# A fused scan and two-layer MLP kernel: ScalarE's ramps placed ahead of g's high halves in the first tile, and chunk 4's decayed state moved

## The diff under test

Two things are moved. ScalarE issues the ramps of steps 2 to 15 one place earlier: that of step 2 right behind that of step 1, and that of step m + 1 ahead of g's high half of step m. The product that adds the decayed state of chunk 3 goes from the end of the ramp-up to behind the scores of chunk 4; VectorE's decay of the state that this makes goes from ahead of w_lo(2) to behind the gate and the mask of step 0. With them the bank of h of step 1 becomes O_BANK in place of O_BANK + 2, h of step 1 waits for the first tile's x parts in place of the decay, and o of step 0 waits for the decay.

```diff
-SPARE_BANK = O_BANK + 2
+SPARE_BANK = O_BANK
...
                 if m == 1 and s is sem:
-                    pe.wait_ge(s["u0"], decayed(FIRST))
+                    pe.wait_ge(s["xlo"], FIRST - 1)
...
             if m == 0:
                 pe.wait_ge(s["ar"], 2)
+                if s is sem:
+                    pe.wait_ge(sem["u0"], decayed(FIRST))
...
             if slots is not None:
                 pe_scores(pe, FIRST)
+                pe_kv1(pe, FIRST - 1)
             pe_h(pe, s, 1)
...
         def act_mlp(act, s, urgent=None, later=None):
             for m in range(STEPS):
-                act_ramp(act, s, m)
+                if not 2 <= m < FT:
+                    act_ramp(act, s, m)
+                if m == 1:
+                    act_ramp(act, s, 2)
...
                 if later is not None and m < FT:
                     later(act, m)
+                if 2 <= m < FT - 1:
+                    act_ramp(act, s, m + 1)
                 if m < FT:
                     act_g_hi(act, s, m)
...
         def dve_urgent(dve, m):
             if m in STEP_MASK:
                 dve_mask(dve, STEP_MASK[m])
+            if m == 0:
+                dve_state_decay(dve, FIRST, 0)
...
             w_lo(dve, sem, 1)
-            dve_state_decay(dve, FIRST, 0)
             w_lo(dve, sem, 2)
...
             pe_pick(pe, 3, range(KT))
-            pe_kv1(pe, 3)
             pe_mlp(pe, sem, pe_slots, pe_flag)
```

## The program it belongs to

```python
for t in range(S):                       # B, H, S, D = 4, 8, 768, 48
    state = alpha[:, :, t, :, None] * state + einsum('bhd,bhe->bhde', k[:, :, t], v[:, :, t])
    y[:, :, t] = einsum('bhd,bhde->bhe', q[:, :, t], state)
x = y.transpose(0, 2, 1, 3).reshape(3072, 384)
h = x @ moe_w_in                         # 384 -> 2048
g = where(h >= 1, h, where(h <= -1, 0, (h + 1) ** 2 / 4))
x = g @ moe_w_out                        # 2048 -> 384
h = x @ moe2_w_in
out = (h * cos(h)) @ moe2_w_out
```

## The kernel as it stood

| | before |
|---|---|
| median of 3 runs | 882.89 us |
| profiled execution, its time / its span | 882.88 / 881.1 us |
| busy PE / DVE / ACT | 871.0 / 607.6 / 415.8 us |
| granted TensorE clock, share of full speed | 0.998 |
| chain that ended last | PE 96%, DVE 2%, issue 1% |
| 25 to 50 us: PE / DVE / ACT busy | 23.94 / 22.73 / 16.17 us |
| 50 to 60 us: PE / DVE / ACT busy | 8.48 / 9.80 / 5.55 us |
| 60 to 70 us: PE / DVE / ACT busy | 10.00 / 9.86 / 6.47 us |
| 90 to 100 us: PE / DVE / ACT busy | 10.00 / 9.90 / 5.92 us |
| 120 to 200 us: PE / DVE / ACT busy | 80.00 / 61.27 / 35.42 us |

### Profiler output for the unedited kernel

One profiled execution on the slowest core, in us unless ns is written; L12 is line 12 of the kernel. 1 busy time (PEld: TensorE's weight loads), 2 busy tenths in 40 slices (PEclk: granted clock), 3 DMA queues, 4 the chain that ended last, 5 costly groups with the idle time before them and its releaser, 6 DMA issues.

```text
span 881.1 us, 16061 instructions
## 1 busy us (share of the span) xinstructions
PE 871.0 (99%) x6528; PEld 712.0 (81%) x6528; DVE 607.6 (69%) x993; ACT 415.8 (47%) x739; POOL 0.8 (0%) x10
## 2 busy tenths in 40 slices
PE   8999999999999999999999999999999999999997
PEld 7777888888888888878888888888888888888886
DVE  8899987677777777745677865556556565565653
ACT  5655544344435334433455644544544544544543
POOL 0000000000000000000000000000000000000000
PEclk9999999999999999999999999999999999999999
DMA  6754332225123221301443301101001001000001
GB/s 189 217 172 149 119 113 77 76 61 172 41 78 119 72 79 49 109 2 36 161 163 107 144 1 72 37 1 72 36 1 73 36 0 73 36 1 0 36 1 39
DMA packets 31343, 66.53 MB, mean 76 GB/s; under 512 B 3232, under 2 KB 18080, under 8 KB 29728
## 3 DMA queue, kind: packets, MB, share of 16 engines
q1 hardware_dynamic: 30992, 65.39, 22.6%
q10 hardware_dynamic: 272, 0.05, 0.0%
HBM read 47.35 MB, written 18.09 MB: 74 GB/s over the span
## 4 chain that ended last, share of the span: by engine, by line
PE 96%; DVE 2%; issue 1%; DMA 0%; ACT 0%; SPq 0%; ACTq 0%; DVEq 0%
PE ps L555 45%; PE ps L514 44%; PE ps L352 2%; PE ps L441 2%; PE ps L393 1%; PE ps L426 1%; PE ps L248 1%; DMA raw_sb<-raw 0%; DVE dec_sb L314 0%; DVE dec_sb L301 0%; PE ps L404 0%; DVE w_hl L503 0%; DVE h_sb L570 0%; DVE kx_sb L310 0%; DVE am_sb L366 0%
## 5 line engine op out<-in xcount | busy, mean ns | idle before, releaser
L555 PE MATMUL ps<-g_hl,w_hl 128*128 128x512 f32 x1728 | 428.6, 392 | 0.0
L514 PE MATMUL ps<-x_hl,w_hl 128*128 128x512 f32 x1728 | 423.5, 390 | 2.5 <-ACT a_sb L566 2.2
L514 PEld LDWEIGHTS ps<-x_hl,w_hl 128*128 128x128 f32 x1728 | 323.8, 188 | 72.0 <-DVE w_hl L503 2.5
L555 PEld LDWEIGHTS ps<-g_hl,w_hl 128*128 128x128 f32 x1728 | 321.1, 188 | 70.6 <-DVE g_hl L586 0.4
L582 ACT ACTIVATE g_hl<-g_sb 128x512 fp32r<-128x512 f32 x192 | 120.6, 628 | 152.0 <-DVE g_sb L575 147.5
L586 DVE TENSOR_TENSOR g_hl<-g_sb,g_hl 128x512 fp32r<-128x512 f32 x192 | 131.9, 687 | 58.4 <-ACT g_hl L582 58.3
L599 DVE TENSOR_SCALAR a_sb<-h_sb 128x512 f32<-128x512 f32 x96 | 41.0, 427 | 140.0 <-ACT h_sb L593 140.0
L593 ACT ACTIVATE h_sb<-ps,bias 128x512 f32<-128x512 f32 x96 | 66.1, 688 | 120.5 <-PE ps L514 120.5
L607 ACT ACTIVATE h_sb<-a_sb 128x512 f32<-128x512 f32 x96 | 60.7, 633 | 66.3 <-DVE a_sb L602 66.3
L566 ACT ACTIVATE a_sb<-ps,bias 128x512 f32<-128x512 f32 x96 | 65.8, 685 | 42.6 <-PE ps L514 42.0
L570 DVE SCALAR_TENSOR_TENSOR h_sb<-a_sb 128x512 f32<-128x512 f32 x96 | 65.9, 687 | 21.4 <-ACT a_sb L566 21.4
(11 more groups left out here) (68 smaller groups left out, 303.2 us busy)
## 6 DMA issues: line engine op xcount, KB each, us to landing
w_raw<-w SPq DMA_DIRECT2D x32, 384.0 KB, 3.4
raw_sb<-raw SPq DMA_DIRECT2D x22, 448.0 KB, 4.6
x_dram<-o_hl SPq DMA_DIRECT2D x6, 1536.0 KB, 5.9
x_hl<-x_dram SPq DMA_DIRECT2D x6, 1536.0 KB, 6.4
raw_sb<-raw SPq DMA_DIRECT2D x22, 228.4 KB, 3.2
v_sb<-v_in SPq DMA_DIRECT2D x24, 192.0 KB, 2.8
out<-o_hl SPq DMA_DIRECT2D x17, 256.0 KB, 2.1
x_dram<-y_sb SPq DMA_DIRECT2D x40, 96.0 KB, 2.1
```

What stands on the lines that cost most here:

```text
L514: mm = pe.matmul(ps[:, bank, :], w_hl[:, j, a, k * P:(k + 1) * P], x_hl[:, slot, c, k, :], start=k == 0 and i == 0, stop=k == KT - 1 and i ...
L555: mm = pe.matmul(ps[:, O_BANK + k, :], w_hl[:, j, a, DM + k * P:DM + (k + 1) * P], g_hl[:, m % 3, c, :], start=j == 0 and i == 0, stop=j = ...
```

## A guess before measuring

In the first tile's opening steps TensorE hangs on VectorE's full queue and ScalarE's ramps. Waits of 1.52 + 0.16 less 0.23 of slip leave 1.45 us of gain, giving 881.4 us, range 880.6 to 882.6 us.

## On the chip

The edit hardly moved the run time (-0.12%).

| | before | after |
|---|---|---|
| median of 22 runs each | 883.11 us (882.55 to 883.54) | 882.03 us (881.27 to 883.64) |
| ratio of the runs, 95% interval | | 0.9988 (0.9983 to 0.9994) |
| span of the profiled execution | 881.1 us | 880.4 us |
| PE busy, 50 to 60 us | 8.48 us | 10.00 us |
| PE busy, 100 to 120 us | 20.00 us | 19.05 us |

The change gains 1.08 us by the medians, within the predicted range and within 0.2%. The two rows of PE's busy time show where: the idle time between 50 and 60 us is gone, and 0.95 us of new idle time stands between 100 and 120 us.

What follows compares the result with a forecast made beforehand.

Steps and rivals of the forecast that it cites:

- within 0.2%: Whole kernel: time within 0.2% of the kernel before, chance 0.60; faster by over 0.2% had 0.35, slower 0.05.
- the sum: Waits before h 5 and h 4 less o of step 1's slip: 1.52 + 0.16 - 0.23 = 1.45 us gained.
- which waits go, and where VectorE takes over: Steps 3 to 5: TensorE's ramp waits of 0.52, 0.16, 1.52 us go; o of step 1 starts about 47.0 by VectorE.
- the moved decay in the full queue: Chunk 4's state decay, behind VectorE's first gate, delays what follows by about 0.38 us; o of step 1 slips 0.23.
- the moved product is absorbed in h 0's wait: State-adding product, moved from before h 0 to behind the scores, is absorbed in h 0's wait for x.
- the value of a removed wait: At steps 3 to 5, a removed wait counted as its idle time: 1.52 us before h 5, 0.16 before h 4.
- later the gain is kept: Step 9: 3.5 us of slack between g's low half and o, against 1.45 us gain plus 0.38 us VectorE delay.
- The way to slower that was named: Ramp waiting for h before g's high half: 0.4 us in each of 13 steps, 884.6 to 884.9 us; slower had 0.05.

## Afterwards

### Why the prediction was right in its sum and wrong in two of its steps

The prediction said 881.4 us against 882.9: 1.45 us gained, range 880.6 to 882.6, most likely within 0.2%. Measured were 882.03 us, ratio 0.9988 (0.9983 to 0.9994), 1.08 us by the medians of 22 runs each. The way and the size hold, but the nearness of the number is in part luck: by the traces 2.40 us were won and 1.24 lost again, and the sum had the first too small and the second not at all.

In what follows h m is the nine products that make the hidden layer of step m, o m the nine that add the step to the output, the ramp is ScalarE's reading of h that frees the shared bank for the next h, and the gate is what VectorE makes of the ramp. Times in a trace are compared from the start of h 0.

**Main cause.** Ramps that run as soon as their h ends took away TensorE's waits for the shared bank. With the ramps' new order alone the kernel took 881.53 us against 883.19 (ratio 0.9983); with the state's move alone 883.38 (ratio 1.0001). TensorE was 2.10 us ahead at the first products of chunk 5 and 2.40 us ahead from 88 to 111 us. Then about half was given back: ahead of h 17 TensorE waited 0.95 us for the ramp of step 16, and 1.16 us of lead were left, close to the 1.08 us of the medians.

**Right: which waits go, and where VectorE takes over.** The prediction had TensorE's three waits for ramps, 0.52 us before h 3, 0.16 before h 4 and 1.52 before h 5, all go, with the first won for nothing because o of step 1 hangs on VectorE. The three are gone, and o of step 1, forecast for about 47.0, began at 46.95 behind a wait of 0.43 us for g's low half. So the 0.52 us won at h 3 were indeed lost there.

**Right in kind, a little too large: the moved decay in the full queue.** The state's decay now stands behind VectorE's first gate, and the prediction put that at 0.38 us on VectorE and 0.23 us at o of step 1. Measured from h 0's start, g's low half of step 1 began at 14.05 us before and 14.31 after, 0.26 us later, and o of step 1 at 14.95 and 15.06, 0.11 us later. With the ramps' new order alone, the decay in its old place, they began at 14.07 and 14.81.

**Wrong: the moved product is absorbed in h 0's wait.** The prediction had the product that adds the state vanish in h 0's wait for x. It left h 0's wait for x, which grew from 0.21 to 0.67 us, and went in front of h 1, where there is no wait: h 1 began 3.50 us behind h 0's start in place of 3.16, and the products of chunk 4 0.29 us later. In the changed kernel o of step 1 waits for VectorE, which hides it. With the state's move alone, where that wait does not stand, h 5 came 0.28 us later than before. The chain of waits in front of it puts that down to the decay, 0.26 us in VectorE's queue, and does not pass over the product. So the product's delay was absorbed after all, but behind h 1 and by later waits for other engines, and what the move costs is the decay.

**Mis-sized: the value of a removed wait.** The sum counted idle time alone, 1.52 + 0.16 - 0.23 = 1.45 us. But the wait of 1.52 us before h of step 5 cost TensorE 1.80: from o of step 2 to the products of chunk 5 took 5.98 us before and 4.18 after. Idle time is counted from the end of the last product's record, and without a wait the next product starts 0.17 us before that end; another 0.11 us went behind the restart. The wait of 0.16 cost 0.41: from o of step 1 to o of step 2 took 4.62 us before (46.77 to 51.39) and 4.21 after (46.95 to 51.16). With these, 1.80 + 0.41 - 0.11 = 2.10 us, the lead that was measured at chunk 5. A further wait of 0.08 us at 85 us, which the sum did not have, was worth 0.33 (4.50 against 4.17 us from the o ahead of it to the products behind it). A wait is safest priced from start to start. The Trainium skill (Perfetto Trace Analysis, the section on the Tensor Engine instruction) says that a matmul's end in a trace is modelled and not observed. No run here can show that; the traces have records of 2.20 us beside starts 2.04 us apart.

**Wrong: "later the gain is kept".** This rested on one step with 3.5 us of slack, step 9, for which it held (2.2 us were left). It failed at steps 14 to 16. By step 14 VectorE has no more weights to split and has run ahead: its gate was ready at 105.01. The ramp of step 15, now ahead of g's high half of step 14 in ScalarE's queue, had to wait for the end of h 15 and ran at 105.86. The half was made at 106.44, VectorE idled 2.09 us, and its gate of step 15 came only 0.56 us sooner than before the change, while TensorE was 2.40 us ahead. The mask of the next scores, ScalarE's copy of them and its copy of the scan's output, y, hang on that, and the ramp of step 16, still in the old order, stood behind them. With the ramp of step 15 alone put back behind the half the kernel took 880.58 us (ratio 0.9970, 0.9959 to 0.9981) with no wait ahead of h 17; with the ramp of step 16 moved forward as well, VectorE's idle time stayed but the wait went, and the kernel took 880.78 us (0.9974, 0.9963 to 0.9985). So the loss takes both: a ramp too early for its h, and the next one too late. By the traces the first of these two kept 2.41 us of lead to the end and the second 2.13, since there the late VectorE also emptied the first output tile 0.50 us later, and o of step 16, which waits for its first bank, came late; the timed ratios do not tell the two apart.

**The way to slower that was named** was this same one, a ramp that waits for h in front of g's high half. It was priced as 0.4 us in each of 13 steps, which gave 884.6 to 884.9 us. It happened once with effect, at step 14, where VectorE's queue was no longer full, and cost 0.95 us of idle time and 0.29 us beyond it. At step 12 the ramp also ran behind the gate, at 96.48 against 96.38, but VectorE was splitting the last weights until 97.84 and lost nothing.

### What to carry to other kernels

When an operation is moved ahead of another in an in-order queue, compare, for every step and not for one, which of the two inputs is ready first: here the ramp came before the gate in steps 2 to 11 and in step 13, was 0.10 us behind it in step 12, where other work hid that, and 0.85 us behind it in step 14, where nothing did. Look hardest at the first and last step of the moved range, where the new order meets the old. When a wait of TensorE is priced, take it from start to start across the wait, beside the same stretch without one; the idle time alone was short by 0.25 to 0.29 us for each, and a delay of 0.27 us stood in one trace with no idle time at all.

### What the runs showed of the hardware

Groups of nine 128x512 products started 2.04 us apart without a wait. A wait cost TensorE more than its idle time, and by nearly the same amount whatever its length: 0.25 us more for 0.08 us of idle time, 0.25 for 0.16, 0.28 for 1.52 and, ahead of h 17 (5.41 us from o of step 14 to the products of chunk 9 in place of 4.17), 0.29 for 0.95, at a granted clock of 1.00 (the upper level, 2.4 GHz) in each of these stretches. Of the 0.28 us, 0.17 are the overlap of two products' records, which a wait does away with; what the other 0.11 are made of, these runs do not show.

ScalarE sat idle before the ramp of step 15 while g's high half behind it had its input for 0.85 us (105.01 to 105.86), and made the half only at 106.44.

A delay can stand in a trace without any idle time: with the ramps of steps 15 and 16 both moved, 4.35 us lay between the starts of h 18 and h 19, where 4.09 us lay between them with neither moved, and the profile gives no wait for either.
